# Key exponentials and the first key contraction one step later, and a quartered output tail, in a fused attention and MLP kernel

**Profile.** The page is one execution under the profiler, slowest core; times in us unless marked ns, Lnnn a source line. Parts: engine busy times, 40 slices in busy tenths (PEclk is TensorE's granted clock), DMA queues, the critical chain, the costliest instruction groups (busy, mean ns, idle before and its releaser), DMA issues.

```text
span 838.8 us, 17762 instructions
## 1 busy us (share of the span) xinstructions
PE 824.2 (98%) x7619; PEld 803.3 (96%) x7619; DVE 375.5 (45%) x641; ACT 295.4 (35%) x598; POOL 104.9 (13%) x74
## 2 busy tenths in 40 slices
PE   7999999999999999999999999999999999999997
PEld 5779999999999999999999999999999999999997
DVE  5667883578736786359654421221212212212111
ACT  3675753467434665345333212111112111111111
POOL 1511641003200032004200010100100100000000
PEclk9999999999999999999999999999999999999999
DMA  6756525185232821437535112012001101201101
GB/s 119 179 136 222 179 68 168 35 287 139 82 91 57 289 88 52 177 103 263 194 131 164 51 38 76 1 30 85 1 1 63 51 1 51 63 1 38 38 0 38
DMA packets 99197, 80.75 MB, mean 96 GB/s; under 512 B 63409, under 2 KB 86833, under 8 KB 97073
## 3 DMA queue, kind: packets, MB, share of 16 engines
q1 hardware_dynamic: 98368, 79.44, 31.0%
q10 hardware_dynamic: 752, 0.20, 0.1%
HBM read 61.79 MB, written 17.83 MB: 95 GB/s over the span
## 4 chain that ended last, share of the span: by engine, by line
PE 97%; DVE 1%; ACT 1%; issue 1%; ACTq 0%; DVEq 0%
PE qnb L1119 8%; PE qnb L1117 8%; PE qnb L1118 8%; PE mb L1117 7%; PE mb L1118 7%; PE mb L1119 7%; PE pjb L1119 6%; PE pjb L1117 6%; PE pjb L1118 6%; PE kvb L1124 5%; PE qnb L1124 4%; PE tpb L1117 2%; PE kvb L1119 2%; PE kvb L1117 2%; PE tpb L1119 2%; PE tpb L1118 2%
## 5 line engine op out<-in xcount | busy, mean ns | idle before, releaser
L1038 DVE SCALAR_TENSOR_TENSOR c_lo<-qnb,c_hi 128x384 fp32r<-128x384 f32 x94 | 52.4, 558 | 282.8 <-ACT c_hi L810 282.8
L810 ACT ACTIVATE c_hi<-qnb 128x384 fp32r<-128x384 f32 x94 | 46.3, 492 | 294.3 <-PE qnb L1119 290.4
L1117 PE MATMUL qnb<-u_hi,w_b 128*128 128x384 f32 x384 | 129.7, 338 | 0.0
L1119 PE MATMUL qnb<-u_hi,w_b 128*128 128x384 f32 x384 | 128.4, 334 | 0.0
L1118 PE MATMUL qnb<-u_lo,w_b 128*128 128x384 f32 x384 | 128.4, 334 | 0.0
L548 POOL TENSOR_TENSOR g_lo<-cv,g_hi 128x576 fp32r<-128x576 f32 x31 | 54.0, 1741 | 245.9 <-DVE g_hi L852 238.3
L1118 PEld LDWEIGHTS qnb<-u_lo,w_b 128*128 128x128 f32 x384 | 72.1, 188 | 0.0
L1117 PEld LDWEIGHTS qnb<-u_hi,w_b 128*128 128x128 f32 x384 | 72.1, 188 | 0.0
L1119 PEld LDWEIGHTS qnb<-u_hi,w_b 128*128 128x128 f32 x384 | 72.1, 188 | 0.0
L1117 PE MATMUL mb<-x_hi,winr 128*128 128x288 f32 x224 | 68.4, 306 | 0.1
L1118 PE MATMUL mb<-x_lo,winr 128*128 128x288 f32 x224 | 66.0, 295 | 0.0
(11 more groups left out here) (278 smaller groups left out, 1838.3 us busy)
## 6 DMA issues: line engine op xcount, KB each, us to landing
winr<-wi_dram SPq DMA_DIRECT2D x24, 512.0 KB, 4.9
woutr<-wo_dram SPq DMA_DIRECT2D x11, 1024.0 KB, 5.6
stage<-in_moe_w_ch_dram SPq DMA_DIRECT2D x32, 256.0 KB, 4.1
us<-u_dram SPq DMA_DIRECT2D x6, 768.0 KB, 4.8
ua<-u_dram SPq DMA_DIRECT2D x6, 768.0 KB, 4.7
qr<-in_q_dram SPq DMA_DIRECT2D x32, 128.0 KB, 3.0
vt<-in_v_dram SPq DMA_DIRECT2D x32, 128.0 KB, 3.2
wi_dram<-winr SPq DMA_DIRECT2D x8, 512.0 KB, 3.9
```

The source lines that it names most:

```text
L810: nc.scalar.activation(c_hi[:, j % CR, :], CH[j % 2][:, 0:TW], ACT.Relu).then_inc(s_chh, 1)
L1038: nc.vector.scalar_tensor_tensor(out=c_lo[:, j % CR, :], in0=CH[j % 2][:, 0:TW], scalar=0.0, in1=c_hi[:, j % CR, :].bitcast(F32), op0=ALU. ...
L1117: mm(o, a_hi, b_hi, start=start, stop=False)
L1119: return mm(o, a_lo, b_hi, start=False, stop=stop)
```

**Timings so far.**

- median of 3 runs: 838.63 us (838.49 to 840.66)
- the profiled execution's own time: 840.61 us
- its span in the profile: 838.8 us
- mean granted TensorE clock: 0.996
- busy TensorE, VectorE, ScalarE, GpSimd: 824.2, 375.5, 295.4, 104.9 us
- TensorE's share of the chain that ended last: 97%
- TensorE's waits from the start to 69 us: 2.5 us for feat (two, one of 2.0), 2.1 us for x_lo (three of 0.7), 1.8 us for feat_t at the very start, 0.8 us for xq, 0.7 us for qf
- TensorE's waits from 69 us to the end: 1.1 us for xt_lo, 0.5 us for mix, 0.3 us for y

**Computes.**

```python
def phi(x):                                   # q, k: (4, 8, 576, 64), w_phi: (64, 128)
    proj = einsum('bhsd,df->bhsf', x, w_phi)
    proj = proj - max(abs(proj), axis=-1, keepdims=True)
    return concatenate([exp(proj), exp(-proj)], axis=-1)
q_p, k_p = phi(q), phi(k)
kv = einsum('bhsf,bhsd->bhfd', k_p, v);  z = sum(k_p, axis=2)
attn = (q_p @ kv) / (q_p @ z + 1e-06)
x = attn with heads side by side              # (4, 576, 512)
h = relu(x @ w_in)                            # 1024 channels
conv = 3-tap convolution of h along the tokens, per channel
x1 = (h * sigmoid(conv)) @ w_out
u = x1 + V^T U^T x1                           # token mixing of rank 32
out = u + relu(u @ w_ch1) @ w_ch2             # 2048 channels, float32 (4, 576, 512)
```

**Patch.** For the first five pairs the exponentials of K0 and K1 are each taken one tick later than before on ScalarE, so that K0's come in the tick after the second query exponentials of the pair before (until now just ahead of them), and K1's in the same tick as TL's. On TensorE the contraction of K0 comes one tick later, behind the contraction of the queries of the pair before, as it was already where the gated MLP runs alongside. For the output of the first three pairs (quartered) the transpose of the tail is done by two 64x64 matmuls with the identity that write side by side into the same 64 columns, ahead of the four other transposes, and its high and low parts then take one instruction each in place of two.

```diff
--- before.py
+++ after.py
@@ -112,6 +112,10 @@
 
     def plain(kind, g):
         return kind != "o" and g < PLAIN
+
+    def quartered(g):
+
+        return PERIOD * g + T_OUT < MLP0 - 1
 
 
     XLN = {}
@@ -285,6 +289,13 @@
         PJ, QN, M = ps("pjb", [P, 2, 512]), ps("qnb", [P, 2, 512]), ps("mb", [P, 2, 512])
         KV = KVT[:, 0:4 * VW].rearrange("p (s h n) -> p s h n", s=2, h=2)
         OTAIL = KVT[:, 4 * VW:4 * VW + P]
+
+        def otail(g):
+
+            if quartered(g):
+                return [(slice(0, P), OTAIL[:, 0:TAIL])]
+            return [(rows, OTAIL[rows, rows]) for rows in HROWS]
+
         NUM = QN[:, :, 0:(TM + 1) * VW].rearrange("p h (t n) -> p h t n", n=VW)
 
         LASTB = [TP[:, :], KVT[:, :], QN[:, 0, :], QN[:, 1, :], PJ[:, 0, :], PJ[:, 1, :], M[:, 0, :], M[:, 1, :]]
@@ -649,8 +660,8 @@
                     if g >= XS:
                         act.wait_ge(s_hid, 2 * J1 * ((g - XS) // PAIRS + 1))
                     copy(x0_hi[:, g % XS, 0:MAIN], TP[:, :])
-                    for rows in HROWS:
-                        last = copy(x0_hi[rows, g % XS, MAIN:S], OTAIL[rows, rows])
+                    for rows, o in otail(g):
+                        last = copy(x0_hi[rows, g % XS, MAIN:S], o)
                     last.then_inc(s_xh, 1)
 
             def query_features(g, half):
@@ -747,9 +758,12 @@
                 use = tp_use(tick - 1)
                 if use is not None:
                     transposed_high(*use)
+
+                for u in (K0, K1):
+                    g = here(tick, u + 2)
+                    if g is not None and g < PLAIN:
+                        key_features(g, u)
                 g, u = unit_at(tick - 1)
-                if b is None and g is not None and u == K0:
-                    key_features(g, u)
                 if (b, m) == (0, J1):
                     act.wait_ge(s_const_rdy, 2)
 
@@ -764,7 +778,7 @@
                 if m != J1 + 2:
                     mlp(b, m, 0)
                 g, u = unit_at(tick - 1)
-                if (b is not None or u != K0) and g is not None and u <= TL:
+                if g is not None and (u == TL or u < TL and g >= PLAIN):
                     key_features(g, u)
                 mlp(b, m, 1)
                 g = here(tick, 4)
@@ -894,8 +908,8 @@
                     last = sub(lo[:, :], TP[:, :], hi[:, :].bitcast(F32))
                 if kind == "o":
                     sub(x0_lo[:, g % XS, 0:MAIN], TP[:, :], x0_hi[:, g % XS, 0:MAIN].bitcast(F32))
-                    for rows in HROWS:
-                        last = sub(x0_lo[rows, g % XS, MAIN:S], OTAIL[rows, rows],
+                    for rows, o in otail(g):
+                        last = sub(x0_lo[rows, g % XS, MAIN:S], o,
                                    x0_hi[rows, g % XS, MAIN:S].bitcast(F32))
                 if kind == "t":
                     last = sub(xl_lo[:, :], TP[:, 0:P], xl_hi[:, :].bitcast(F32))
@@ -1146,9 +1160,13 @@
                 if kind == "o":
                     pe.wait_ge(s_num, g + 1)
                     pe.wait_ge(s_kvd, min(g + 2, NP))
+                    if quartered(g):
+                        for rows in HROWS:
+                            mm(OTAIL[rows, 0:TAIL], at[rows, g % 2, token_slot(TM), rows], ident[rows, rows], start=True, stop=True)
                     for t in range(TM):
                         last = nc.tensor.transpose(TP[:, t * P:(t + 1) * P], at[:, g % 2, token_slot(t), :], ident[:, :])
-                    last = nc.tensor.transpose(OTAIL, at[:, g % 2, token_slot(TM), :], ident[:, :])
+                    if not quartered(g):
+                        last = nc.tensor.transpose(OTAIL, at[:, g % 2, token_slot(TM), :], ident[:, :])
                 last.then_inc(s_tp, 1)
 
             def project_plain(g, u):
@@ -1364,9 +1382,6 @@
                     for n in (2 * NF, NF):
                         mm(QN[:, 0, 0:n], feat_t[:, 0, 0, :], feat_t[:, 0, :, :].rearrange("p s f -> p (s f)")[:, 0:n],
                            start=True, stop=True)
-                new = here(tick, K0 + 2)
-                if b is None and new is not None:
-                    contract_k(new, K0)
                 for half in range(2):
                     g = here(tick, FM0 + half)
                     if g is not None:
@@ -1380,7 +1395,7 @@
                     for half in range(0 if mlp_at(tick - 1)[0] is not None else 1, 2):
                         contract_q(g, half)
                 g = here(tick, K0 + 3)
-                if g is not None and mlp_at(tick - 1)[0] is not None:
+                if g is not None:
                     contract_k(g, K0)
                 g = here(tick, TL + 2)
                 if g is not None:
```

**Forecast.** TensorE was taken to bound the kernel, so time moves only where it idles or its order lets it idle less: 2.9 us in the first pair plus 0.9 in later pairs, 3.8 us in all, giving 834.8 us, range 832.9 to 836.8.

**Effect.** The edit hardly moved the run time (-0.48%).

The changed kernel takes 836.09 us (median of 8 runs, 835.50 to 837.31), the kernel before 839.54 us in the same comparison (8 runs, 838.20 to 842.19). The ratio is 0.9952 with a 95% interval of 0.9937 to 0.9966: faster by 0.34% to 0.63%, or 2.9 to 5.3 us, with 4.0 us (0.48%) in the middle; the two medians alone differ by 3.45 us. The profiled execution has a span of 833.8 us, where that of the kernel before had 838.8; its own time is 835.55 us.

A forecast was written before the change was run, and what follows sets the result against it.

The forecast's parts named there:

- The bound: TensorE bounds the kernel, also in the attention stage before the gated MLP; it hardly waits later, so gains reach the end.
- The first pair, 2.2 to 3.1 us, taken as 2.9: Tail projection and query transposes fill TensorE's 2.02 us wait for the first key exponentials: 2.2 to 3.1 us gained, 2.9 taken.
- the new start: First pair: the first query projection, at 14.37 before, starts near 11.2 if the clock holds, near 12.2 if it falls.
- the fall of the clock: First pair before the change: the key contraction ran at granted clock 0.50 after the idle stretch, taking 2.00 us.
- The later pairs, 0.9 us: Three pairs with a 0.69 us wait for the attention output's low halves: 0.9 us gained in all.
- The wait for the tail's low half: Attention output, three later pairs: one instruction for the tail instead of two steps saves about 0.2 us of a 0.69 us wait.
- The two small matmuls for the tail: Output of three later pairs on TensorE: they save perhaps 0.1 us more in each.
- ending the query exponentials sooner: Later pairs: with the key exponentials out of the way, they end near 58.3 instead of 59.67, just as the tail transpose does.
- The second pair, nothing: Second pair: no gain, as one short wait replaces another.
- The way to be slower: ScalarE cannot finish query copy and both remaining key exponentials in one step: 1 us waits in five pairs, about 840; slower 0.03.

**Why the prediction was right.**

The forecast was 834.8 us within 832.9 to 836.8, a gain of 3.8 us, made of 2.9 us in the first pair and 0.9 us in the later ones. The changed kernel took 836.09 us; the gain was 0.48% or 4.0 us (2.9 to 5.3). The kernel before had a median of 838.63 us in the three runs known at the time and 839.54 in the comparison, which is why the gain fits better than the absolute time. The mechanism was right; that the gain fits so closely is in part luck, as the next paragraphs say.

The main cause is that work was put into a wait of TensorE. At the start TensorE idled 2.02 us for the exponentials of the first key unit, because their contraction stood ahead of everything else in its order. With the contraction a step later, the tail projection and the query transposes run in that time. From the first key projection to the first query projection it took 7.69 us before and 4.47 after. With this move made for the first pair alone, and nothing else changed, the kernel took 837.37 us against 841.29 beside it (0.44%, 3.7 us, by the ratio). Part of this is the clock: among runs whose mean clock, 0.999 or more, leaves no room for such a fall, the same move gave 1.9 us (837.50 against 839.37), and the whole change 3.1 us (836.06 against 839.17), where the forecast was 3.8.

Point by point:

- *The bound.* The prediction said that TensorE bounds the kernel already before the gated MLP, and that what it gains there reaches the end. Right: the gated MLP's first matmul came 5.05 us earlier in the profile, 0.52 us of it by an earlier start that is not the change's, and the span was 5.0 us shorter. In one other profile, of the kernel with the move in the first pair alone, 0.6 us was lost again behind that point, where TensorE once waited 0.9 us for the MLP's weights.
- *The first pair, 2.2 to 3.1 us, taken as 2.9.* The upper end is 14.37 - 11.2 = 3.2 by its own figures. The mechanism was right, and the new start too (forecast near 11.2 on the old time scale; 4.47 us behind a key projection at 6.68 is 11.15). What was taken as given was the fall of the clock before the change. The first profile showed it, 0.50 granted after the wait and 2.00 us for the contraction; but in another profile of the same kernel the same wait left the clock at 1.00 and the contraction took 1.15 us. So the first pair gave 3.22 us where the clock fell before and 1.82 (6.29 - 4.47) where it did not: 2.9 lies between the two, and the median of the kernel before mixes both kinds of execution. That it lay well was luck, as the forecast took the fall as certain. Four unused matmuls in the wait held the clock and took away 1.42 us of this stretch by themselves; the rest is the moved work.
- *The later pairs, 0.9 us.* They gave about 1.3: from the first query projection to the gated MLP it was 54.33 us in an undisturbed profile before and 53.00 after. The sum was too small by 0.4 us and its terms were differently made up. The wait for the tail's low half fell by 0.40 us and not by 0.2, since both engines need one instruction instead of two (0.43 and 0.45 us became 0.22 and 0.21), though 0.17 us of it returned as a wait for the query exponentials. The two small matmuls for the tail, put at perhaps 0.1 us, saved nothing: from the last key projection ahead of them to the transposes behind them it was 1.34 us before and after. The move, without the quartered tail, saved 0.22 us in a pair (a period of 11.94 us against 12.16, one 0.20 us longer projection taken off), and the tail alone 0.17; both together 0.37 (11.79 us). The forecast had the move help by ending the query exponentials sooner. The move alone left every wait of these pairs as it was, 0.69 us for the low half, and saved its 0.22 us all the same: the key contraction and the query contraction ahead of it take less time in the new order.
- *The second pair, nothing.* Right of the waits: one of 0.48 us for the key exponentials became one of 0.53 for the query's. But the pair gained 0.21 us by the new order of the contractions: from the tail transposes to the next query projection it was 26.36 - 21.00 = 5.36 us before and 22.41 - 17.26 = 5.15 after. This term was missing, and with it four pairs times 0.2 us.
- *The way to be slower*, that ScalarE might not finish the query copy and both remaining key exponentials in one step, did not come true: the query copy wait (0.78 us) is gone, and TensorE's matmuls wait nowhere for key exponentials before 69 us.

What the forecast did not see is how much the two halves need each other. With only the contraction moved on TensorE the kernel took 0.85% longer than before (4.9 us of waits for query exponentials that stood behind the key's, none there before), with only the exponentials moved on ScalarE 0.74% longer (8.5 us of waits for key exponentials, against 2.5 before). Both together gain 4.0 us.

Three things stay open. Runs of the kernel before with a mean clock of 0.997 or less took 3.1 us more than those with 0.999 or more (842.17 and 839.06), but the fall in the first wait accounts for only 1.4 us of it; where the rest goes was not traced. The mean clock does not tell, as it also counts falls after the last matmul. And a query projection near 35 to 47 us is stretched by 0.2 us or cut by a gap of 0.91 us in some profiles, with no wait for data; its cause was not tested. Last, it was not tested why the contractions take less time in the new order.

**What to carry to other kernels.**

Where an engine that bounds the kernel waits at the head of its order, look for independent work that stands behind the wait and can go ahead of it, and move the producer's order with it: half of such a move cost 6 to 7 us here, where the whole gained 4. When the gain is priced, look at the places where the moved work lands too: here 0.2 us in each of four pairs came from the new order alone, without any wait. A wait costs its length and may cost clock as well, in some executions and not in others, so one profile is not enough to price it, and times are best compared among runs of the same clock; a few unused matmuls in the wait separate the two. Before moving a call up, list all that it reads: a tail projection put ahead of the query contractions made the kernel 0.9 us slower, as its input was copied behind the same exponentials.

**What the runs showed of the hardware that was not expected.**

The same wait of 2.02 us before the same matmuls was followed by a granted clock of 0.50 in two profiles of the kernel before and of 1.00 in a third, which moved the first query projection by 1.4 us; over all kernels that keep the wait unfilled it was four profiles and two. The clock fell behind shorter waits too, of 1.08 and 1.54 us, each with one of 0.69 us shortly ahead of it. The same 32 matmuls of the key contraction took 1.15 to 1.19 us from their start to that of the next group ahead of the query contraction, and 1.03 to 1.04 behind it, at the same granted clock. And two 64x64 matmuls with an identity (four in the trace) that together write 128 rows by 64 columns took no less time in TensorE's order than one transpose of 128x128: the stretch from the projection ahead of the output transposes to the group behind them was 1.34 us either way; what they saved was on the engines that read the result, 0.2 us each.
